# One second-layer matrix loaded during the experts, three spare matrix places, a smaller area for dynamic DMAs

### What does this kernel compute?

```python
def _moe_ref(x, w_gate, w_noise, noise, w1, w2):      # x [1536, 512], w1 [8, 512, 1024], w2 [8, 1024, 512]
    ...
    for e in range(E):
        for k in range(2):
            mask = top2[:, k] == e
            h = np.maximum(x[mask] @ w1[e], 0.0)
            out[mask] += top2_w[mask, k, None] * (h @ w2[e])
    return out

def _moe2_ref(x, phi, w1, w2):                        # phi [512, 32], w1 and w2 as above, other values
    logits = x @ phi
    d = exp(logits - logits.max(0)); d /= d.sum(0) + 1e-09
    slot_input = (d.T @ x).reshape(E, S_per_e, D)
    for e in range(E):
        h = np.maximum(slot_input[e] @ w1[e], 0.0)
        slot_out[e] = h @ w2[e]
    c = exp(logits - logits.max(1)); c /= c.sum(1) + 1e-09
    return c @ slot_out
```

### Which lines change?

The first second-layer matrix of the soft mixture (`v2[0]`) is loaded in `experts`, on SyncE's queue behind expert 1's matrices, into a place of its own (`soft_ahead`) that coincides with the first of the spare places of the soft mixture. There are three spare places instead of two (`EXTRA = 3`), so the matrices of the soft mixture's own loads are 1 to 7: 1 and 2 go without a wait, 3 waits on `si_done`, 4 to 7 on the first to fourth `h_step`. `proj` moves into the end of the room that held the sums. The kernel reserves 2 KB instead of 16 KB per partition for the descriptors of the dynamic DMAs that GpSimd issues.

```diff
@@ experts
         h_hi, h_lo = sb("h_hi", [P, FC, N], F32R), sb("h_lo", [P, FC, N], F32R)
+        shared.hold_second_layer_slot(ctx)
         rows = sb("rows", [TL, TT, DM])
...
             for e in range(1, E):
+                if e == 2:
+                    shared.load_ahead(sp, v2)
                 if e >= 2:
                     n, off = chunk_range(sp, e - 1)
                     sp.wait_ge(y_done, off * KC)
@@ soft_mixture
-        EXTRA = 2
+        EXTRA = 3
-        sb("sums_room", [P, NT * DM])
+        sums_room = sb("sums_room", [P, 2 * s.FC * s.CHUNK])
...
-        w2s = [y.rearrange("p (c n) -> p c n", c=FC) for y in w2_at]
+        w2s = [shared.ahead] + [y.rearrange("p (c n) -> p c n", c=FC) for y in w2_at[1:]]
...
-        proj = sb("proj", [P, GT * P])
+        proj = sums_room[:, NT * DM:NT * DM + GT * P]
...
-        w2_loaded = [sem(f"w2_loaded{e}") for e in range(E)]
+        w2_loaded = [shared.ahead_loaded] + [sem(f"w2_loaded{e}") for e in range(1, E)]
...
-            for e in range(E):
+            for e in range(1, E):
                 if e == EXTRA:
                     sp.wait_ge(si_done, 1)
                 elif e > EXTRA:
@@ Shared
+    def hold_second_layer_slot(self, ctx):
+        self.ahead_at = -(-self.nc.sbuf_base // 32) * 32
+        s = self.s
+        ahead = ctx.enter_context(self.nc.sbuf_tensor("soft_ahead", [P, s.KC * s.F], F32))
+        self.ahead = ahead[:, :].rearrange("p (c n) -> p c n", c=s.FC)
+
+    def load_ahead(self, sp, v2):
+        sp.dma_start(self.ahead, v2[0].rearrange("(c p) n -> p c n", p=P)).then_inc(self.ahead_loaded, 16)
@@ kernel
-    nc = _bacc.Bacc("TRN2", target_bir_lowering=False, num_devices=1)
+    nc = _bacc.Bacc("TRN2", target_bir_lowering=False, num_devices=1, dynamic_dma_scratch_size=2048)
```

More of the change, by code:

```diff
@@ L782, in _, with experts @@
             v.tensor_scalar(shared.list_rows[0:s.TILE, 0:s.COLS], lists_ps, k["dummy_f"][0:s.TILE, 0:1], None, ALU.add)
-def experts(nc, s, k, w1, w2, v1, phi, dram, shared):
+def experts(nc, s, k, w1, w2, v1, v2, phi, dram, shared):
     E, KC, FC, F, DM, NT = s.E, s.KC, s.FC, s.F, s.DM, s.NT
@@ L1122, in soft_mixture @@
         sem = lambda name: ctx.enter_context(nc.semaphore(name))
-        EXTRA = 2
+        EXTRA = 3
         assert shared.sums_at == -(-nc.sbuf_base // 32) * 32
-        sb("sums_room", [P, NT * DM])
+        sums_room = sb("sums_room", [P, 2 * s.FC * s.CHUNK])
+        assert 2 * s.FC * s.CHUNK >= NT * DM + GT * P
         x2 = shared.x2
+        assert shared.ahead_at == -(-nc.sbuf_base // 32) * 32
         extra = sb("soft_extra", [P, EXTRA * KC * F])
@@ L1454, in __init__ @@
         self.x_stored = [sem(f"x_stored{j}") for j in range(s.XRING)]
+        self.ahead_loaded = sem("ahead_loaded")
         self.piece_hi = sem("piece_hi")
@@ L1581, in build @@
         shared.hold_second(ctx)
-        experts(nc, s, k, w1, w2, v1, phi, dram, shared)
+        experts(nc, s, k, w1, w2, v1, v2, phi, dram, shared)
         soft_mixture(nc, s, k, v1, v2, dram, shared, out)
```

### What did one profiled run look like?

How to read it: one execution, slowest core, us unless ns; L and a number is a source line. 1 busy time by engine, 2 the same in 40 slices (tenths; PEclk the granted TensorE clock), 3 DMA queues, 4 the chain that set the end, 5 groups by cost and what they waited for, 6 DMA issues and landing times.

```text
span 733.7 us, 11191 instructions
## 1 busy us (share of the span) xinstructions
PE 667.7 (91%) x4114; PEld 556.4 (76%) x4114; DVE 380.4 (52%) x626; ACT 331.1 (45%) x598; POOL 230.9 (31%) x305
## 2 busy tenths in 40 slices
PE   4899999999999996499999999999999999948986
PEld 2767767676777674399999999999999999724334
DVE  4586767768586884843535343444444352113122
ACT  5576757676675774113425343434334341112012
POOL 8847355361817000060140505050312314200000
PEclk9999999999999998569999999999999999978998
DMA  8910212303030000047280909173643958669994
GB/s 208 379 22 22 66 42 45 87 2 87 13 74 22 23 22 23 1 99 239 97 226 25 298 2 294 28 240 84 194 130 145 282 219 268 218 226 398 353 361 173
DMA packets 71300, 105.26 MB, mean 143 GB/s; under 512 B 31000, under 2 KB 39192, under 8 KB 70864
## 3 DMA queue, kind: packets, MB, share of 16 engines
q1 hardware_dynamic: 62496, 86.17, 35.0%
q0 software_dynamic: 8752, 18.38, 10.6%
HBM read 87.54 MB, written 16.99 MB: 142 GB/s over the span
## 4 chain that ended last, share of the span: by engine, by line
PE 51%; DMA 3%; DVE 1%; issue 1%; SPq 1%; ACT 0%; DVEq 0%; POOLq 0%; ACTq 0%
PE psum_c L918 12%; PE psum_c L920 12%; PE psum_c L919 12%; PE psum_d L1286 2%; DMA w_plain<-in_moe_w 2%; PE psum_c L940 2%; PE psum_c L913 1%; PE psum_c L952 1%; PE psum_c L953 1%; PE psum_c L954 1%; PE psum_d L1234 1%; PE psum_c L965 1%; PE psum_d L1267 1%; DMA x<-y_sums 1%; SPq L1213 1%
## 5 line engine op out<-in xcount | busy, mean ns | idle before, releaser
L896 POOL DMA_INDIRECT y_sums<-y_rows,give x32 | 52.0, 1625 | 207.1 <-ACT y_rows L1008 167.8
L457 DVE TENSOR_REDUCE row_max<-psum_a 128x1 f32<-128x768 f32 x96 | 91.6, 954 | 45.9 <-PE psum_a L557 45.4
L369 ACT ACTIVATE probs<-psum_a,row_max 128x768 f32<-128x768 f32 x96 | 86.6, 902 | 35.9 <-DVE row_max L457 35.0
L918 PE MATMUL psum_c<-x_hi,w_parts 128*128 128x416 f32 x256 | 91.2, 356 | 0.5 <-DVE h_lo L1067 0.5
L920 PE MATMUL psum_c<-x_lo,w_parts 128*128 128x416 f32 x256 | 90.3, 353 | 0.0
L919 PE MATMUL psum_c<-x_hi,w_parts 128*128 128x416 f32 x256 | 90.1, 352 | 0.0
L1067 DVE SCALAR_TENSOR_TENSOR h_lo<-psum_c,h_hi 128x416 fp32r<-128x416 f32 x64 | 37.8, 590 | 95.9 <-ACT h_hi L1018 95.8
L1544 DVE TENSOR_TENSOR w_parts<-w_plain,w_parts 128x2048 fp32r<-128x2048 f32 x30 | 68.6, 2289 | 32.6 <-ACT w_parts L1522 32.6
L567 PE MATMUL psum_a<-ident,probs 128*128 128x128 f32 x576 | 81.7, 276 | 2.3 <-DVE p_t L461 2.3
L1018 ACT ACTIVATE h_hi<-psum_c 128x416 fp32r<-128x416 f32 x64 | 33.2, 518 | 104.2 <-PE psum_c L920 104.2
L918 PE MATMUL psum_c<-h_hi,w_parts 128*128 128x416 f32 x224 | 80.0, 357 | 0.0
(11 more groups left out here) (234 smaller groups left out, 1072.9 us busy)
## 6 DMA issues: line engine op xcount, KB each, us to landing
w_plain<-in_moe_w SPq DMA_DIRECT2D x34, 1024.0 KB, 12.6
w_plain<-in_moe_w SPq DMA_DIRECT2D x12, 2048.0 KB, 13.3
soft_extra<-in_moe_w SPq DMA_DIRECT2D x2, 2048.0 KB, 24.5
y_sums<-zeros POOLq DMA_DIRECT2D x13, 256.0 KB, 10.0
early_room<-in_q SPq DMA_DIRECT2D x16, 192.0 KB, 4.0
early_room<-in_k SPq DMA_DIRECT2D x16, 192.0 KB, 4.1
early_room<-in_v SPq DMA_DIRECT2D x16, 192.0 KB, 2.5
x_rows<-x_all SPq DMA_DIRECT2D x8, 384.0 KB, 3.6
```

What stands on the lines that cost most here:

```text
L369: nc.scalar.activation(probs[step % RING][:, :, :], sc[step % 2], ACT.Exp, bias=row_max[:, step % 4:step % 4 + 1], accum_out=den[:, step % ...
L457: nc.vector.tensor_reduce(row_max[:, step % 4:step % 4 + 1], sc[step % 2], AX.XY, ALU.max, negate=True).then_inc(max_done, 1)
L896: nc.gpsimd.indirect_dma_start(out=dram["y"], out_offset=bass.IndirectOffsetOnAxis(ap=give[:, t:t + 1], axis=0), in_=y_rows[:, t, :], in_o ...
L918: nc.tensor.matmul(out, hi, a_hi, start=first, stop=False)
```

### How long did it take before?

| what | us or value |
|---|---|
| time, median of three | 734.42 |
| profiled execution, span | 735.41, 733.7 |
| TensorE busy (matmul) | 667.7 (91%) |
| VectorE, ScalarE, GpSimd busy | 380.4, 331.1, 230.9 |
| `experts` at 440 to 480: TensorE busy, DMA share | 40.00 of 40.00, 0.50 |
| sums back in place (first group), first L1234 turn | 654.78 |
| `si_done` releases the third matrix on SyncE's queue | 678.59 |
| first-layer products (L1286) | 681.20 to 696.87 |
| second-layer products (L1306) | 700.61 to 717.80 |
| output products (L1315, L1316, L1319) | 718.74 to about 729.2 |
| indirect scatter-add (L896): GpSimd busy per issue, issue to landing | 1.6, 8.9 |
| indirect gather (L869): GpSimd busy per issue, issue to landing | 1.0, 7.3 |

### What did the forecast say?

The prediction took the full DMA stream to bound the soft mixture before the change, and TensorE's own work after it. Terms of 3.4 us (waits) and 1.4 us (clock) sum to 4.8 us, giving 729.6 us, range 727.4 to 733.6.

### Faster or slower?

Change in run time: -0.55%.

The kernel after takes 730.59 us (median of six runs, 728.99 to 731.13), the kernel before 734.43 us (six runs, 732.67 to 735.8). The ratio is 0.9945 with a 95% interval of 0.993 to 0.996, so 3.8 us or 0.55% less. The profiled execution of after took 729.18 us with a span of 727.5 us. It is one of the faster executions of its kernel, and the profiled one of before (735.41 us) one of the slower of its own: the spans differ by 6.2 us, more than the medians do.

What follows compares the result with a forecast made beforehand.

Steps and rivals of the forecast that it cites:

- The waits: Soft mixture's second-layer products: last half matrix lands 5.3 to 5.9 us earlier, products end near 714.4 instead of 717.80, 3.4 us.
- The clock: First nine output products, at 0.43 us each after the waits: without waits the clock stays up, up to 1.8, counted 1.4 us.
- The experts: Expert stage: TensorE is busy throughout and DMA engines stand half idle, so loading 2 MB more there should cost nothing.
- The rival of the small descriptor area: Indirect DMAs: GpSimd waits for earlier ones to land, gathers come late in some seven chunks, about 745 us; slower 0.09.

### Why was the prediction right?

I predicted 729.6 us (727.4 to 733.6) and faster with a chance of 0.77. Measured were 730.59 us against 734.43, a ratio of 0.9945 (0.993 to 0.996).

**The main cause.** Before the change TensorE came to the last second-layer products of the soft mixture ahead of their matrices, and it paid for that twice: with the waits, and with a lowered clock behind them. The change takes one of the eight matrices (2.1 MB) out of the full DMA stream of this stage, so the last half matrix lands 9.5 us after the first of these products instead of 15.3 us. Measured from the load of the sums, the stage takes 84.1 us before and 79.5 us after. Of the 4.6 us, the stretch of the second-layer products gives 3.24 (17.30 to 14.06 us), the output products 1.65 (11.99 to 10.34 us), and the stretch ahead of them 0.4, which is within its scatter (50.57 to 50.98 us in seven of eight traces); the tail, in which the last stores land, takes back 0.7. In the medians 3.8 us of this are seen, with an interval of 2.9 to 5.1 us (0.7% and 0.4% of 734.4).

**The waits: right, 3.4 us forecast, 3.2 measured.** I said that 2.1 MB less in a full stream brings the last half 5.3 to 5.9 us forward, and that TensorE's own 13.8 us then decide. It comes 5.8 us sooner, and the 128 records run in 13.97 us without a wait; the last half is there 3.6 us before it is needed (9.5 against 13.1 us), where I had said 2 to 3. Of the 3.2 us some 0.8 are not waiting but the last round at the low clock (1.82 us for eight records, 1.06 without it).

**The clock: right, 1.4 us forecast, 1.65 measured.** That the slow output products (0.43 us each) came from idle time ahead of them was an inference from the rows. The kernel before with TensorE's last two waits filled by three extra products, and nothing else changed, shows it: the matrices come no sooner than before, but the granted clock in the four microseconds from 718 is 1.00 instead of 0.50, the stretch of the output products falls to 10.34 us, the value of the kernel after, and the whole takes 733.61 us against 734.27 (ratio 0.9983, 0.9972 to 0.9995), although the extra work delays the last round by 0.6 us. (I had read nine output products at 0.43 us; it is 0.77 us for the first and 0.43 for eight.)

**The experts: right.** I said that 2 MB more cost nothing there. From the first load of expert 1 to the load of the sums the kernel takes 322.47 us against 322.27, and kernels with nothing added there take up to 322.66.

**The rival of the small descriptor area: it did not happen.** I had named as the strongest way to a slower kernel (745 us) that GpSimd must wait for room to write descriptors. The kernel before with the area of 2 KB alone takes 733.93 us against 734.27, ratio 0.9996 (0.9983 to 1.001); GpSimd issues its indirect DMAs 0.30 us apart as before.

**The step that was missing: the stores.** The forecast ended with the last output product and took the rest as unchanged. The stretch from the last copy of the output to the end grew from 3.8 to 4.5 us: in the last microsecond of the stores one DMA engine of 16 is still at work (share 0.06), where the kernels with the shorter end have 0.55 to 0.79. All four traces of kernels with three spare places show it, none of the four with two; moving the output to the other kernel's address, or away from it, changed nothing. A packet of instructions of 16 KB falls amid the stores where the end is long, but that it is the cause was not tested.

**Where luck helped.** In the traces the parts cancel: 0.2 us less from the waits, 0.25 more from the clock, 0.4 of scatter ahead and 0.7 lost at the end make 4.6 us against the 4.8 forecast. The medians show 3.8 us, so most of the 1.0 us between 729.6 and 730.59 is in no term of the stage; their interval of 2.9 to 5.1 us holds both figures.

**What the forecast did not see: a second way to much of the gain.** It gave the whole gain to the 2.1 MB that leave the stage, and for the kernel after that holds. Its third spare place keeps the matrix that was loaded in the experts; two matrices go ahead of the wait for the slot inputs, as before. But a third place can also be used to lengthen the queue. With it and nothing loaded in the experts the kernel takes 732.01 us (ratio 0.996, 0.9943 to 0.9978), 2.3 us less than before with the same bytes in the stage: the stream keeps 386 GB/s from 680 to 695 where it fell to 346, the last wait shrinks to 1.09 us, and the clock stays up, which alone is 1.65 us. With half of the matrix (1 MB) in the experts and the other half queued early the time is 731.0 us and the stage 79.5 us, all of the gain. So the change is larger than it needs to be, and beyond the first megabyte it buys slack. It is a threshold and not a price per byte: once the matrices are no longer waited for, TensorE's 13.97 us decide.

### What carries over to other kernels?

When a stage that streams its weights runs the transfers full, look for room for the first of them in the stage before, and move only as much as removes the wait at the end; the gain stops where the engine's own work takes over. Price such a wait with what comes behind it: here waits that cost 3.2 us, a slow last round included, were followed by 1.65 us of half-speed output products, and a kernel whose matrices came as late but which filled the gaps with unused products did not pay the 1.65 us. And when loads are released by the consumer's progress, look at how many are queued at each release: here one 2 MB matrix alone ran at 392 GB/s, but near the change to the next, which was released only shortly before, the rate fell to 234 and 310 GB/s; with one more queued it stayed at 386.

### What was not expected of the hardware?

- With one or two 2 MB transfers queued the 16 DMA engines moved 346 GB/s at a busy share of 0.98 over 15 us; with one more queued 386 GB/s at 1.05. A busy share of 0.98 did not mean that the stream was at its best.
- Eight traces fall into two groups by the tail, 3.6 to 3.8 us and 4.5 to 4.6 us. In the longer one a single DMA engine of 16 (share 0.06 to 0.09) works through the last microsecond of the stores. The source address and the pace of the issues are excluded; a 16 KB instruction packet that holds one engine for 0.95 us amid the stores is a candidate that was not tested.
- A wait of 1.09 us ahead of the last round left the clock at 2.4 GHz. With waits of 0.54 and 1.54 us ahead of the last two rounds the clock was at 1.2 GHz for the last round and the first nine output products in one trace. With waits of 0.80, 0.78 and 1.53 us in another the last round still ran at full pace, and only output products were slow.
